# Gate sums moved to the middle of a chunk, the logits' copy ahead of the angles, and unread matmuls in two places, in an attention and mixture kernel

### What is the reference?

```python
# attention: 4 batches, 8 heads, 576 positions, head size 64
# heads 0-3: the last 32 positions; heads 4-7: positions of equal residue mod 32, causal
attn = softmax(where(mask, q @ k.T / 8, -1e9)) @ v
x = attn rearranged to (2304, 512)
# dense: w_in 512x2048, w_out 2048x512
h = x @ w_in
x = (h * cos(h)) @ w_out
# routing: 8 experts, 288 tokens each, the largest logits first
logits = x @ w_gate
for idx in argsort(-logits.flatten()):
    tok, e = idx // 8, idx % 8
    if assigned[tok] >= 0 or counts[e] >= 288: continue
    assigned[tok] = e; counts[e] += 1
for e in range(8):
    out[assigned == e] = relu(x[assigned == e] @ w1[e]) @ w2[e]   # 512x1024, 1024x512
```

### What does the change do?

The folds of the gate sums (three matmuls, one for each 128 tokens) are issued before the middle third of the fourth hidden chunk instead of before its last third. VectorE copies the logits before the two angle instructions of the tile's last step instead of behind them. TensorE gets matmuls of 128 x 128 by 128 columns whose result nobody reads: 26 ahead of the attention, 20 behind its first scores, 10 in each of the last two slots and the four behind them, 16 ahead of the block's end; and 10 to 20 at each of several points of the first search and up to the first round of the second, some of them behind a wait for a new semaphore that VectorE raises.

```diff
--- before.py
+++ after.py
@@ -42,6 +42,7 @@
 SEED, DMA_SEED = 2, 16
 PTS, VCOLS = 4, 4 * TQ * D
 IN_FLIGHT = 2
+WARM_START, WARM_SCORES, WARM_TAIL, WARM_END = 26, 20, 10, 16
 PIECE_PAIRS, TILE_PAIR = (10, 13), 11
 QKS = 3
 INV2PI = 0.15915494309189535
@@ -381,9 +382,21 @@
                     transposes(b, j - LAG_T)
                 if run(LAG_PV) and j % 2 == 0:
                     attend(b, j - LAG_PV)
-
+                if b == 0 and j == 0:
+                    keep_warm(WARM_SCORES, ps_o2[1])
+                if b == B and j < MAX_LAG - 1 or b == B - 1 and j >= UNITS - 2:
+                    keep_warm(WARM_TAIL, ps_s4[0])
+
+            def keep_warm(n, bank):
+
+                for _ in range(n):
+                    nc.tensor.matmul(bank[:, 0:P], identb[:], identb[:], start=True, stop=True)
+
+            pe.wait_ge(s_const, 5)
+            keep_warm(WARM_START, ps_o2[1])
             pe.wait_ge(s_const, 11)
             stream(slot)
+            keep_warm(WARM_END, ps_s4[0])
 
         @block.vector
         def _(dve):
@@ -704,7 +717,7 @@
                     last.then_inc(s_log, 1)
 
             def folded(t, m):
-                if m == SUB - 1:
+                if m == 1:
                     pe.wait_ge(s_parts, t + 1)
                     for part in range(SUB):
                         fold_logits(part)
@@ -821,9 +834,10 @@
             def tile(t, last):
                 for f in range(FC - LAG if last else FC):
                     split = f - 1 if f or isinstance(t, int) else None
+                    if f == FC - 1:
+                        copy_logits(t)
                     step(t * FC + f + LAG, (f + LAG) % FC,
-                         meanwhile={FC - 3: lambda: (copy_rows(t), copy_parts(t)),
-                                    FC - 1: lambda: copy_logits(t)}.get(f, lambda: None),
+                         meanwhile=(lambda: (copy_rows(t), copy_parts(t))) if f == FC - 3 else lambda: None,
                          weights=lambda: low_weights(t, split, last)
                          if split is not None and piece_at(t, split, last) is not None else None)
                 if last:
@@ -986,6 +1000,7 @@
 
         s_v = sem("route_op")
         s_above, s_cnt = sem("above"), sem("cnt")
+        s_keys, s_crowd, s_owners = map(sem, ["keys", "crowd", "owners"])
         s_mem, s_rank, s_who, s_ids_ps, s_ids, s_eno = map(sem, ["mem", "rank", "who", "idsps", "ids", "eno"])
         s_back, s_lastrows, s_lastout = map(sem, ["back", "lastrows", "lastout"])
         s_w = [[sem(f"w{i}_{p}") for p in range(WCH)] for i in range(2)]
@@ -1242,7 +1257,20 @@
                 for c in range(DC):
                     last = nc.tensor.transpose(ps_y[m][:, c * P:(c + 1) * P], xT[:, c, m * P:(m + 1) * P], identf[:])
                 last.then_inc(s_back, 1)
+            def keep_warm(n):
+
+                for _ in range(n):
+                    nc.tensor.matmul(ps_y[DC - 1][:, 0:P], after[:], ones[:], start=True, stop=True)
+
+            def warm_until_compared(k):
+                keep_warm(WARM_FIRST)
+                pe.wait_ge(s_keys, k + 1)
+                keep_warm(WARM_KEYS)
+                pe.wait_ge(s_crowd, k + 1)
+                keep_warm(WARM_CROWD)
+
             pe.wait_ge(s_tab, N_TABLES)
+            warm_until_compared(0)
             for k in range(LAST):
                 slot = 0
                 for r, n in enumerate(COUNTED):
@@ -1253,6 +1281,8 @@
                         last = nc.tensor.matmul(ps_r[:, 0:n], crowd[:, c, :], above[:, c, 0:n],
                                                 start=c == 0, stop=c == NB - 1)
                     last.then_inc(s_cnt, 1)
+                    if k == 0 or k == 1 and r == 0:
+                        keep_warm(WARM_ROUND)
                     if r == 0:
                         advance(reach(k, slot))
                         slot += 1
@@ -1262,7 +1292,11 @@
                 slot += 1
                 ranks(k)
                 if k == 0:
+                    keep_warm(WARM_ROUND)
+                    pe.wait_ge(s_owners, 1)
+                    keep_warm(WARM_CROWD)
                     place_ids(0)
+                    warm_until_compared(1)
                 assert slot == len(QUOTAS), slot
             advance(reach(LAST, 0))
             ranks(LAST)
@@ -1323,6 +1357,7 @@
                      V.tensor_scalar(flip[:], bits, 31, 0x7fffffff, ALU.arith_shift_right, ALU.bitwise_and))
                 step(V.tensor_tensor(mark[:], choice[:], across(w8[:], E), ALU.mult),
                      V.tensor_tensor(order[:], bits, flip[:], ALU.bitwise_xor))
+                dve.sem_inc(s_keys, 1)
                 step(V.tensor_reduce(markmax[:], mark[:], AX.X, ALU.max),
                      V.tensor_scalar(low[:], order[:], (1 << LOW_BITS) - 1, None, ALU.bitwise_and),
                      V.tensor_scalar(highi[:], order[:], LOW_BITS, None, ALU.arith_shift_right))
@@ -1352,7 +1387,7 @@
                 step(V.tensor_tensor(blkno[:], past[:, :, 1], past[:, :, 2], ALU.add),
                      V.tensor_tensor(inblk[:], past[:, :, 0:SBN], past[:, :, 1:SBN + 1], ALU.subtract))
                 step(V.scalar_tensor_tensor(row[:], blkno[:], -float(SB), pos[:], ALU.mult, ALU.add))
-                V.tensor_tensor(who[:, :, 0, :], inblk[:], over(blockno[:], SBN), ALU.mult)
+                V.tensor_tensor(who[:, :, 0, :], inblk[:], over(blockno[:], SBN), ALU.mult).then_inc(s_owners, 1)
                 V.tensor_scalar(who[:, :, 1, :], inblk[:], lane[:], None, ALU.mult)
                 for first in range(0, NB, HOT):
                     part = slice(first, first + HOT)
@@ -1376,7 +1411,7 @@
                 late = LATE if k > 1 else 0
                 step(V.tensor_tensor(cand[:], choice[:], over(free[:], E), ALU.mult))
                 V.tensor_copy(crowd[:].rearrange("p c (r e) -> p c r e", e=E),
-                              cand[:].unsqueeze(2).to_broadcast([P, NB, P // E, E]))
+                              cand[:].unsqueeze(2).to_broadcast([P, NB, P // E, E])).then_inc(s_crowd, 1)
                 V.tensor_tensor(wanted[:], markmax[:], free[:], ALU.mult)
                 for r, n in enumerate(COUNTED):
                     if r == 0 or r == HIGH_ROUNDS:
@@ -1533,6 +1568,7 @@
 
 AHEAD = 4
 AHEAD_OF_ROWS = 3
+WARM_FIRST, WARM_KEYS, WARM_CROWD, WARM_ROUND = 20, 18, 10, 14
 LATE, AMID, RANKED = 4, 11, (9, 4)
 ROWS_AT = ((5, 6, 6, 7), (4, 4, 6, 6))
 QUOTAS = [34, 10, 8, 9, 7, 9, 11, 18]
```

### What does the profiler show before the change?

One profiled execution on the slowest core, in us unless ns is written; L12 is line 12 of the kernel. 1 busy time (PEld: TensorE's weight loads), 2 busy tenths in 40 slices (PEclk: granted clock), 3 DMA queues, 4 the chain that ended last, 5 costly groups with the idle time before them and its releaser, 6 DMA issues. The chain is left out here.

```text
span 849.5 us, 16777 instructions
## 1 busy us (share of the span) xinstructions
PE 776.8 (91%) x6128; PEld 736.3 (87%) x6128; DVE 588.1 (69%) x1486; ACT 457.4 (54%) x1066; POOL 209.4 (25%) x258
## 2 busy tenths in 40 slices
PE   6888879999999999999999999725999999999995
PEld 4656669998998999999899899625999999989995
DVE  4899959768786686776878666577886786773211
ACT  4999957555555555646555555303264364363451
POOL 5562111422242151252125121001111211211211
PEclk9999989999999999999999999956999999999998
DMA  6897723555666546647565553128697897887961
GB/s 214 269 285 251 238 100 125 197 187 189 206 196 221 192 159 215 226 169 235 186 198 195 178 172 133 68 97 318 237 345 266 294 334 258 315 311 240 354 227 29
DMA packets 73868, 183.26 MB, mean 216 GB/s; under 512 B 7056, under 2 KB 26000, under 8 KB 73792
## 3 DMA queue, kind: packets, MB, share of 16 engines
q1 hardware_dynamic: 49648, 96.19, 32.1%
q0 software_dynamic: 24000, 85.73, 30.4%
q10 hardware_dynamic: 144, 0.31, 0.1%
HBM read 134.50 MB, written 47.71 MB: 214 GB/s over the span
## 5 line engine op out<-in xcount | busy, mean ns | idle before, releaser
L858 ACT ACTIVATE d_angle<-d_angle 128x384 f32<-128x384 f32 x96 | 50.4, 525 | 166.6 <-DVE d_angle L767 166.6
L674 PE MATMUL d_x<-d_gh,k_w_hi 128*128 128x384 f32 x384 | 129.6, 338 | 7.0 <-DVE k_logits L801 6.5
L675 PE MATMUL d_x<-d_gl,k_w_hi 128*128 128x384 f32 x384 | 129.1, 336 | 0.0
L676 PE MATMUL d_x<-d_gh,k_w_lo 128*128 128x384 f32 x384 | 129.1, 336 | 0.0
L763 DVE TENSOR_SCALAR d_turns<-d_h 128x384 int32<-128x384 f32 x96 | 53.3, 556 | 73.8 <-PE d_h L655 73.8
L609 POOL DMA_DIRECT2D w_low<-k_raw x64 | 36.4, 569 | 260.0 <-DVE k_raw L817 260.0
L777 DVE TENSOR_TENSOR d_gl<-d_angle,d_gh 128x384 fp32r<-128x384 f32 x96 | 68.7, 715 | 31.5 <-ACT d_gh L867 28.2
L655 PE MATMUL d_h<-k_xh,k_w_hi 128*128 128x384 f32 x384 | 83.3, 339 | 1.7 <-PEq L140 1.7
L655 PE MATMUL d_h<-k_xl,k_w_hi 128*128 128x384 f32 x384 | 83.2, 339 | 0.0
L655 PE MATMUL d_h<-k_xh,k_w_lo 128*128 128x384 f32 x384 | 82.7, 338 | 0.0
L1507 ACT ACTIVATE k_w_hi<-k_raw 128x1024 fp32r<-128x1024 f32 x64 | 67.4, 1053 | 26.9 <-DMA k_raw<-in_w 26.9
(11 more groups left out here) (213 smaller groups left out, 1732.2 us busy)
## 6 DMA issues: line engine op xcount, KB each, us to landing
k_raw<-in_w POOLq DMA_DIRECT2D x64, 512.0 KB, 5.0
w_low<-k_raw POOLq DMA_DIRECT2D x64, 512.0 KB, 3.1
k_raw<-in_w SPq DMA_DIRECT2D x64, 512.0 KB, 6.5
k_w_lo<-w_low SPq DMA_DIRECT2D x64, 512.0 KB, 7.9
a_v<-in_vW SPq DMA_DIRECT2D x16, 384.0 KB, 6.9
x<-k_plain SPq DMA_DIRECT2D x16, 288.0 KB, 6.5
a_k<-in_kT SPq DMA_DIRECT2D x15, 304.0 KB, 5.5
k_raw<-in_w_in POOLq DMA_DIRECT2D x8, 512.0 KB, 6.9
```

The source lines that it names most:

```text
L674: nc.tensor.matmul(out, wh[1][:, w], gh[f % GR][:], start=f == 0, stop=False)
L675: nc.tensor.matmul(out, wh[1][:, w], gl[f % GR][:], start=False, stop=False)
L676: last = nc.tensor.matmul(out, wl[1][:, w], gh[f % GR][:], start=False, stop=f == FC - 1)
```

### How fast was the old version?

| | |
|---|---|
| median of 3 runs | 849.73 us (848.74 to 852.38) |
| profiled execution, time | 851.29 us |
| profiled execution, span | 849.5 us |
| TensorE matmul busy | 776.8 us, 91% |
| VectorE busy | 588.1 us, 69% |
| ScalarE busy | 457.4 us, 54% |
| mean granted TensorE clock | 0.971 |
| attention, dense, routing and experts | 0 to 117, 117 to 545, 545 to 849.5 us |

### What was expected?

PE was taken to bound the dense stage and experts, a DVE-PE chain the two searches between. Boundary 5.5, search 3.5, attention's end 0.7, less 0.5 for the third unit, sum to 9.2 us: 840.5 us, range 836.5 to 845.5.

### Did it help?

Change in run time: -0.92%.

The changed kernel takes 842.88 us (median of four runs, 841.67 to 843.96), the kernel before 849.74 us. The ratio is 0.9908, interval 0.9887 to 0.9929: 0.9% faster, 6.9 us by the medians and 7.8 us by the ratio. The profiled execution of the change has a span of 839.9 us, 9.6 us under that of before. That is more than the medians differ by, because the profiled execution before was a rather slow one and that of the change the fastest of its four. Each of these is set beside the kernel before as timed along with it: 850.82 us for four of them, 851.72 us for the other two.

The account below looks back on a forecast made before the run.

Parts of the forecast that it names:

- The direction: Whole kernel: faster by over 0.5% with chance 0.87, within 0.5% 0.10, slower 0.03.
- main cause: Dense tile boundary: PE waits 1.3 us five times for the logits' copy; moving it ahead of the angles saves about 5.5 us.
- The search: First two searches: unread matmuls hold 2.4 GHz, which saves 3.5 us on counts, owner sums and a held-up expert chunk.
- the attention: Attention: about 0.7 us gained at its end, and perhaps 0.5 us lost by delaying the third unit.
- The earlier fold sums: Dense tile boundary: the fold sums come some 0.7 us sooner, so they are ready for the earlier copy.
- its share of 74% busy: Dense stage: DVE is busy in only 74%, so it can give back five times 1.1 us, about 5.5 us.
- eight small counts would save 0.25 us each: Search: about eight counts smaller than the 63-column ones save 0.25 us each at 2.4 GHz, by estimate.
- 14 matmuls a gap keep the clock up: Search: fourteen unread matmuls take about 0.8 us, fit the 1.5 us gap ahead of a count, and may hold 2.4 GHz.
- the owners' sums: Search: at 2.4 GHz the owner sums and a held-up expert chunk together save another 0.7 us.
- The two 63-column counts: Search: a 63-column count took 0.72 us before the clock fell, 1.14 us after; two at 2.4 GHz save 0.4 us each.
- the 20 unread matmuls behind the first scores: Attention's start: these 20 may delay the third unit by 0.5 us.
- At the attention's end the step: First dense matmuls at full clock: about 1.9 us to be had, about 0.7 us left after 36 unread matmuls.

Follow-up runs that it names:

- held search: Kernel before with unread matmuls in the two searches alone, more than in the change, so TensorE's clock stays up; 849.63 us against 851.72, ratio 0.9981.

### Why was the prediction right, and where it was not?

The forecast was 840.5 us in a range of 836.5 to 845.5; it came to 842.88. The direction and the main cause were right, two of the other terms were wrong. The search was put 3.5 us too high and the attention some 2 us too low, and the errors partly cancelled: that the time came so near to the forecast is in part luck.

**Main cause: the logits' copy at the tile boundary.** It was said that the next tile's projection waits 1.3 us five times for a copy that stands behind two angle instructions, and that the move brings 5.5 us. It holds: the wait for this copy was the main cost that the change removed. With the copy moved alone the kernel took 846.11 us against 851.72 (ratio 0.9937), TensorE's wait for the logits fell from 6.5 us to 1.2 us, and a tile from 71.1 us to 70.0. These 5.3 us in the trace (5.6 by the medians, 5.4 by the ratio) are most of what the whole change brought, 6.9 us by the medians and 7.8 by the ratio. The first row is TensorE's at the first tile boundary before, the second the same one after:

```profile
201.02 0.45 PE L674 MATMUL d_x<-d_gh,k_w_hi 128*128 128x384 f32 x1 [1.29 <-DVE k_logits L801]
195.15 0.45 PE L687 MATMUL d_x<-d_gh,k_w_hi 128*128 128x384 f32 x1 [0.24 <-DVE k_logits L814]
```

VectorE could give back what was moved, as its share of 74% busy had suggested. The earlier fold sums, which the prediction took along, play no part: in the profile before they were done at 197.4 us, and VectorE came to the copy at 200.8. With both moved the time was no better (845.78 us against 850.82, ratio 0.9948).

```profile
196.63 0.73 PE L701 MATMUL d_x<-d_fold,d_parts 128*128 128x8 f32 x6
```

**The search: 3.5 us expected, none measured.** The step that failed is that eight small counts would save 0.25 us each at the higher clock. It was an estimate by columns, from the 63-column count (1.14 us at the lower clock, 0.72 at the higher). The 31-column counts measure 0.66 us before, at the lower clock, and 0.62 at the higher: 0.04 us each (the first row is of the kernel before, the second of the changed one):

```profile
552.54 0.66 PE L1253 MATMUL e_route<-e_above,e_crowd 128*128 128x31 bf16 x18 [1.47 <-DVE e_above L1389]
542.46 0.62 PE L1281 MATMUL e_route<-e_above,e_crowd 128*128 128x31 bf16 x18 [0.69 <-DVE e_above L1424]
```

A whole round with such a count went from 2.19 us to 2.15, for some 1.5 us of it are VectorE's and the hand-over's. In the changed kernel, between the starts of such a count and of what follows it lie 0.47 us for 18 matmuls, 26 ns each. By the dense matmuls, whose 384 columns pass in 0.17 us at the higher clock, 31 columns would take 14 ns there and 28 at the lower clock (an estimate). So at the higher clock something other than the columns sets the step of so small a matmul, and little is left to gain. The Trainium skill, "TensorE: Matmul & The Clock Gate", section "Wait — 56ns, not 53.3ns?", gives such a floor, about 25 ns from start to start however few the columns; this trace agrees. The second failed step is that 14 matmuls a gap keep the clock up: it fell again at about 551.6 us. TensorE had been idle for 1.55 us ahead of the fifth count, and it fell in the idle stretch of 0.81 us ahead of the sixth. So the ranks' and the owners' sums ran at the lower clock after all. With the search's unread matmuls alone the kernel took 851.35 us against 850.82, ratio 1.0010 (0.9994 to 1.0026). With so many more that the clock stayed at 1.00, the kernel took 849.63 us against 851.72, ratio 0.9981 (0.9960 to 1.0001), and the two searches together were only 0.75 us shorter in the trace. So a held clock would not have brought the 3.5 us either, though the timed runs alone exclude them only just. The two 63-column counts did save their 0.4 us each (1.14 to 0.74 us), but in the changed kernel that was lost again behind them: VectorE had the second search's second count 10.90 us earlier than before (569.58 for 580.48 us), and could begin the low parts of the first expert's rows only 9.89 us earlier (572.11 for 582.00), for TensorE waited 1.67 us for the gathered rows. In all the two searches took 50.3 us in the trace of the change and 50.1 before.

**The attention: 0.2 us expected (0.7 less 0.5), about 2.3 us measured.** The prediction feared that the 20 unread matmuls behind the first scores would delay the third unit, and gave the start no gain; it read the granted clock of 1.00 in the first 20 us as it stood. That is the step that failed. The 12 score matmuls there take 1.60 us and later 0.90, so the clock was at its lower level. In the trace of the change the unread ones bring the higher level forward: the first scores were ready 0.95 us earlier and the third unit's 1.9 us earlier (13.11 us for 15.04), not later. At the attention's end the step was right and the size too small: the dense block's first projection follows its first product by 9.1 us instead of 10.9, 1.8 us less as forecast, and the barrier cost 0.85 us of that (from the last attended product to the first dense one 2.57 us, before 1.72). Yet the last attended product itself came 0.5 us earlier against the stages before it. With all of the attention's unread matmuls alone the kernel took 847.72 us against 850.82, ratio 0.9973. With those of the start alone it took 849.36 us against 850.82, ratio 0.9983 (0.9962 to 1.0003), which leaves open how much the start gives.

**What stays open.** By the traces the attention's part is 4.8 us against the profiled execution before and 3.9 us against the mean (127.4) of the five without it; the timed runs give 2.3 us (interval 1.2 to 3.5). Part of the difference may be that the clock comes up by itself at different moments: in the trace of before at about 22 us, in that with both boundary moves alone at about 21, in that with the copy moved alone at about 17, and in that of the held search, which has no unread matmuls in the attention either, before 11 us with a dip around 14. The order of these moments is that of the first projections: 128.35, 127.67, 126.75 and 125.81 us. In which share of executions it does so was not counted. The last stretch of the kernel, which no part of the change touches, also varied from 253.9 to 255.3 us.

### What carries over to other kernels?

Where a wait is short but comes once a tile, look at what the releasing engine does just before: here a copy of 0.17 us held TensorE for 1.3 us because two longer instructions, whose delay then cost nothing that the times show, stood ahead of it. Before paying for a higher clock, take the duration of the very instruction at both clocks from the trace; matmuls of 31 columns gained 0.04 us in 0.66 here, and the chain's other engine keeps its share. And where a stage is at the start of a program, read the clock from the durations of like matmuls and not from the clock row alone.

### What was not expected of the hardware?

- The granted clock is given as 1.00 for the first 20 us, while 12 score matmuls take 1.60 us there and 0.90 us later, and three transposes 0.74 and 0.47 us. The level is the lower one.
- When it rises by itself differs between executions of the same attention: three transposes first take 0.47 us at 23.3 us (before), 21.4 us (boundary alone), 18.6 us (copy alone) and 10.7 us (held search, with a dip around 14 us).
- A count of 18 matmuls of 31 columns takes 0.62 us at 2.4 GHz and 0.66 us at 1.2 GHz; of 63 columns 0.74 and 1.14 us.
- Idle stretches of 0.69 to 0.74 us ahead of each of three counts left the clock at 1.00 in the changed kernel. It fell with none longer than 1.55 us: after one of that length ahead of the fifth count, in one of 0.81 us ahead of the sixth.
